# Grouping the optional slots of an expert loop by two behind eight certain ones, instead of by three behind five

**Profile.** One profiled execution on the slowest core, in us unless ns is written; L12 is line 12 of the kernel. 1 busy time (PEld: TensorE's weight loads), 2 busy tenths in 40 slices (PEclk: granted clock), 3 DMA queues, 4 the chain that ended last, 5 costly groups with the idle time before them and its releaser, 6 DMA issues.

```text
span 730.0 us, 13734 instructions
## 1 busy us (share of the span) xinstructions
PE 720.6 (99%) x4847; PEld 645.1 (88%) x4847; DVE 332.9 (46%) x548; ACT 278.8 (38%) x525; POOL 200.7 (27%) x234
## 2 busy tenths in 40 slices
PE   7999999999999999999999999999999999999997
PEld 6999999966799999999999988988988989889887
DVE  6787777658745545455465541211312213113121
ACT  5666666434235434355354433212123022031130
POOL 5766677402230220200000003115033042141242
PEclk9999999999999999999999999999999999999999
DMA  7687876243643454423342440000000000010001
GB/s 216 196 233 222 257 227 185 68 126 112 185 133 116 130 150 152 129 87 99 118 129 86 129 118 12 1 12 33 0 22 22 0 32 11 0 43 0 18 25 44
DMA packets 73057, 70.79 MB, mean 97 GB/s; under 512 B 20521, under 2 KB 61481, under 8 KB 73025
## 3 DMA queue, kind: packets, MB, share of 16 engines
q1 hardware_dynamic: 69952, 60.95, 28.5%
q0 software_dynamic: 3072, 9.44, 4.1%
HBM read 60.88 MB, written 9.49 MB: 96 GB/s over the span
## 4 chain that ended last, share of the span: by engine, by line
PE 96%; DVE 1%; issue 1%; DMA 1%; ACT 0%; ACTq 0%; SPq 0%; POOLq 0%; POOL 0%; DVEq 0%
PE bank L797 14%; PE bank L799 14%; PE bank L798 14%; PE b_a L797 10%; PE b_a L799 10%; PE b_a L798 10%; PE b_a L655 4%; PE bank L664 3%; PE bank L704 3%; PE bank L684 3%; PE bank L695 3%; PE bank L731 3%; PE b_a L731 2%; PE bank L675 1%; PE bank L646 1%; PE bank L815 1%
## 5 line engine op out<-in xcount | busy, mean ns | idle before, releaser
L614 POOL TENSOR_TENSOR p_lo<-prod,p_hi 128x512 fp32r<-128x512 f32 x42 | 54.0, 1285 | 333.2 <-ACT p_hi L1082 333.2
L1079 ACT COPY a_sb<-b_a 128x512 f32<-128x512 f32 x48 | 28.3, 589 | 218.2 <-PE bank L799 218.2
L1443 DVE TENSOR_TENSOR prod<-bank,a_sb 128x512 f32<-128x512 f32 x48 | 33.2, 691 | 165.7 <-ACT a_sb L1079 165.7
L1402 DVE SCALAR_TENSOR_TENSOR h_lo<-b_a,h_hi 128x432 fp32r<-128x432 f32 x64 | 38.8, 607 | 99.6 <-ACT h_hi L1033 99.6
L1033 ACT ACTIVATE h_hi<-b_a 128x432 fp32r<-128x432 f32 x64 | 34.1, 532 | 124.2 <-PE b_a L799 124.0
L1301 DVE TENSOR_TENSOR w_lo<-w_raw,w_hi 128x768 fp32r<-128x768 f32 x72 | 67.7, 956 | 5.5 <-ACT w_hi L999 1.2
L797 PE MATMUL bank<-h_hi,w_hi 128*128 128x432 f32 x192 | 69.8, 364 | 0.1
L797 PE MATMUL b_a<-x_hi,w_hi 128*128 128x432 f32 x192 | 69.0, 359 | 0.0
L799 PE MATMUL b_a<-x_hi,w_lo 128*128 128x432 f32 x192 | 68.7, 358 | 0.0
L798 PE MATMUL b_a<-x_lo,w_hi 128*128 128x432 f32 x192 | 68.7, 358 | 0.0
L798 PE MATMUL bank<-h_lo,w_hi 128*128 128x432 f32 x192 | 68.7, 358 | 0.0
(11 more groups left out here) (214 smaller groups left out, 1436.6 us busy)
## 6 DMA issues: line engine op xcount, KB each, us to landing
w_raw<-sets SPq DMA_DIRECT2D x80, 192.0 KB, 3.5
w_raw<-sets SPq DMA_DIRECT2D x40, 384.0 KB, 4.1
ring_all<-qkvf SPq DMA_DIRECT2D x24, 384.0 KB, 4.2
ring_fc<-qkvf SPq DMA_DIRECT2D x24, 192.0 KB, 3.9
ring_all<-qkvf SPq DMA_DIRECT2D x24, 192.0 KB, 3.4
x_recurrence<-x_all SPq DMA_DIRECT2D x24, 192.0 KB, 3.5
w_sb<-w_t SPq DMA_DIRECT2D x8, 512.0 KB, 4.8
wo_sb<-w_out SPq DMA_DIRECT2D x8, 192.0 KB, 4.7
```

The costliest lines, as they stand in the source:

```text
L614: pool.tensor_tensor(p_lo[:, f, :], prod[:, f % 2, :], p_hi[:, f, :].bitcast(F32), ALU.subtract).then_inc(pl_done, 1)
L1079: act.copy(a_sb[:, f % 2, :], b_a[f % 2][:]).then_inc(as_done, 1)
L1402: dve.scalar_tensor_tensor(out=h_lo[:, f % 2, 0:SW], in0=b_h[f % 2][:, 0:SW], scalar=0.0, in1=h_hi[:, f % 2, 0:SW].bitcast(F32), op0=ALU.m ...
L1443: dve.tensor_tensor(prod[:, f % 2, :], b_b[f % 2][:], a_sb[:, f % 2, :], ALU.mult).then_inc(pr_done, 1)
```

**Old kernel.**

| what | value |
|---|---|
| time, median of 3 | 732.15 us (731.8 to 732.44) |
| the profiled execution: time, span | 731.8 us, 730.0 us |
| PE, PEld (weight load) busy | 720.6 us, 645.1 us |
| DVE, ACT, POOL busy | 332.9, 278.8, 200.7 us |
| granted TensorE clock | 9 in each of 40 slices |
| matmuls b_a<-x_hi,w_hi 128x432 (24 in a slot) | 192, mean 359 ns |
| instructions in the profile | 13734 |

**Computes.**

```python
# attention: B, H, S, D = 4, 8, 768, 48; the rows are x (3072 x 384)
state = f[:, :, t, :, None] * state + einsum('bhd,bhe->bhde', k[:, :, t], v[:, :, t])
y[:, :, t] = einsum('bhd,bhde->bhe', q[:, :, t], state)
# experts: w1 (8, 384, 1024), w2 (8, 1024, 384)
expert_idx = argmax(xn @ en.T / tau, axis=1)
for e in range(8):
    mask = expert_idx == e
    h = maximum(x[mask] @ w1[e], 0.0)
    out[mask] = gate_w[mask, None] * (h @ w2[e])
# dense stage
a = x @ w1; b = x @ w2
return (a * b @ w3) @ w_out
```

**Change tried.** The first eight slots now always run, without a comparison: slots 0 to 4 as before, and slots 5 to 7 in a loop of their own. The slots behind them stand in groups of two instead of three, each group behind a comparison. The largest number of slots goes from 17 to 16, and the number of the groups that are compared stays four. The table of slots is one column shorter, and the body of a slot stands in the program of each of PE, ACT and DVE four times instead of three. On SP it stands twice in both.

```diff
--- before.py
+++ after.py
@@ -41,9 +41,7 @@
 SUB = (SW + P - 1) // P
 PITCH = 448
 MORE = (NTOK - 1) // SW
-FIRST = 5
-SERIES = 3
-SLOTS = FIRST + SERIES * -(-(E + MORE - FIRST) // SERIES)
+SLOTS = E + 2 * -(-((NTOK - 1) // SW) // 2)
 WN = KF * DM
 CHUNKS = 4
 RAW = 16 * (KF // CHUNKS + 1)
@@ -54,7 +52,7 @@
 GRP = 512
 NG = NTOK // GRP
 assert SW % 2 == 0 and SW <= 512 and GRP <= NTOK - SW
-assert SUB == BATCH and BATCHES == FIRST + 1 and (E - FIRST) % SERIES == 0 and all((t + 1) * SW <= (t + 1) * BATCH * P for t in range(E))
+assert SUB == BATCH and BATCHES <= E and all((t + 1) * SW <= (t + 1) * BATCH * P for t in range(E))
 FLOOR = -40.0
 CEIL = 60.0
 LEAST = 39.0
@@ -479,12 +477,12 @@
                 load_piece(e, c, t * KF + (KF + (c + 1) * KF // CHUNKS))
 
         slots = sp.value_load(t_count[0:1, 0:1], min_val=E, max_val=SLOTS)
-        with sp.Fori(0, FIRST) as t:
+        with sp.Fori(0, E) as t:
             slot(t)
-        with sp.Fori(0, (SLOTS - FIRST) // SERIES) as m:
-            with sp.If(m * SERIES + FIRST < slots):
-                with sp.Fori(0, SERIES) as u:
-                    slot(m * SERIES + FIRST + u)
+        with sp.Fori(0, (SLOTS - E) // 2) as m:
+            with sp.If(m * 2 + E < slots):
+                with sp.Fori(0, 2) as u:
+                    slot(m * 2 + E + u)
 
         for r in range(4):
             sp.wait_ge(stored[r], 16 * (NT // 4))
@@ -857,12 +855,14 @@
         slots = pe.value_load(t_count[0:1, 0:1], min_val=E, max_val=SLOTS)
         pe.wait_ge(w34_lo_done, KF - 2)
         slot(0, True)
-        with pe.Fori(1, FIRST) as t:
+        with pe.Fori(1, BATCHES - 1) as t:
             slot(t, True)
-        with pe.Fori(0, (SLOTS - FIRST) // SERIES) as m:
-            with pe.If(m * SERIES + FIRST < slots):
-                with pe.Fori(0, SERIES) as u:
-                    slot(m * SERIES + FIRST + u)
+        with pe.Fori(BATCHES - 1, E) as t:
+            slot(t)
+        with pe.Fori(0, (SLOTS - E) // 2) as m:
+            with pe.If(m * 2 + E < slots):
+                with pe.Fori(0, 2) as u:
+                    slot(m * 2 + E + u)
 
 
         def up(g, f, half):
@@ -1056,14 +1056,16 @@
                 split_w(t + 1, f)
 
         act.wait_ge(xT_pad, 1)
-        act.sem_inc(m0h_done, FIRST)
+        act.sem_inc(m0h_done, BATCHES - 1)
         slot(0, True)
-        with act.Fori(1, FIRST) as t:
+        with act.Fori(1, BATCHES - 1) as t:
             slot(t, True)
-        with act.Fori(0, (SLOTS - FIRST) // SERIES) as m:
-            with act.If(m * SERIES + FIRST < slots):
-                with act.Fori(0, SERIES) as u:
-                    slot(m * SERIES + FIRST + u)
+        with act.Fori(BATCHES - 1, E) as t:
+            slot(t)
+        with act.Fori(0, (SLOTS - E) // 2) as m:
+            with act.If(m * 2 + E < slots):
+                with act.Fori(0, 2) as u:
+                    slot(m * 2 + E + u)
 
 
         def split_m(g):
@@ -1352,10 +1354,10 @@
         link(dve.tensor_tensor(s_a, s_in, by_slot(rank_w), ALU.mult))
         link(dve.tensor_reduce(col(1), s_a, AXX, ALU.add))
         link(dve.tensor_scalar(t_expert[:], col(1), -1.0, float(E), ALU.mult, ALU.add))
-        link(dve.tensor_scalar(col(0)[:, 0:(SLOTS - E) // SERIES], slot_no[0:1, E:SLOTS:SERIES, 0], last_slot[0:1, E - 1:E], None,
+        link(dve.tensor_scalar(col(0)[:, 0:(SLOTS - E) // 2], slot_no[0:1, E:SLOTS:2, 0], last_slot[0:1, E - 1:E], None,
                                ALU.is_lt))
-        link(dve.tensor_reduce(col(1)[:, 0:1], col(0)[:, 0:(SLOTS - E) // SERIES], AXX, ALU.add))
-        dve.tensor_scalar(t_count[:, 0:1], col(1)[:, 0:1], float(SERIES), float(E), ALU.mult, ALU.add).then_inc(table_done, 1)
+        link(dve.tensor_reduce(col(1)[:, 0:1], col(0)[:, 0:(SLOTS - E) // 2], AXX, ALU.add))
+        dve.tensor_scalar(t_count[:, 0:1], col(1)[:, 0:1], 2.0, float(E), ALU.mult, ALU.add).then_inc(table_done, 1)
         dve.wait_ge(table_done, 1)
 
 
@@ -1422,14 +1424,16 @@
                 split_w(t + 1, f)
 
         dve.wait_ge(xT_pad, 1)
-        dve.sem_inc(m0l_done, FIRST)
+        dve.sem_inc(m0l_done, BATCHES - 1)
         slot(0, True)
-        with dve.Fori(1, FIRST) as t:
+        with dve.Fori(1, BATCHES - 1) as t:
             slot(t, True)
-        with dve.Fori(0, (SLOTS - FIRST) // SERIES) as m:
-            with dve.If(m * SERIES + FIRST < slots):
-                with dve.Fori(0, SERIES) as u:
-                    slot(m * SERIES + FIRST + u)
+        with dve.Fori(BATCHES - 1, E) as t:
+            slot(t)
+        with dve.Fori(0, (SLOTS - E) // 2) as m:
+            with dve.If(m * 2 + E < slots):
+                with dve.Fori(0, 2) as u:
+                    slot(m * 2 + E + u)
 
 
         def split_m(g):
```

**Forecast.** The prediction took TensorE to bound the kernel, busy 720.6 of 730.0 us. It summed 732.15 + 0.4 us for the extra skip and a little for code jumped over without having run to 732.8 us, range 731.4 to 735.0.

**Effect.** New time over old: 1.0075, so slower.

| | before | after |
|---|---|---|
| time, median of 5 runs beside each other | 731.8 us | 737.4 us |
| ratio (95% interval) | 1 | 1.0075 (1.0057 to 1.0092) |
| profiled execution: time, span | 731.8, 730.0 us | 737.74, 735.8 us |
| last matmul of the slots to the first of the dense stage, start to start | 1.01 us | 4.96 us |

The account below looks back on a forecast made before the run.

Parts of the forecast that it names:

- What bounds the kernel: Whole kernel: TensorE bounds it, busy 720.6 of 730.0 us, and the change adds or removes no matmul.
- Where the change acts: TensorE's loop code between the slots' last matmul and the groups' first, 1.01 us apart; other engines have microseconds in hand.
- The extra skip: TensorE's sequencer after the slots: four skips, not three; 0.73 us less about 0.3 for step and branch, about 0.4 us.
- The failed step: TensorE's skips after the slots: jumping over code that has not run adds only a little to the 0.4 us.
- The likeliest case: Skips after the slots cost about 0.4 us and a little: 732.8 us, time within 0.2% with chance 0.58.
- The named rival: New skips on TensorE's path may fetch one or two blocks, 1.4 us each: about 735.0 us; slower, chance 0.34.

**Why the prediction was wrong.**

- **What bounds the kernel: right.** TensorE had been said to bound it, with unchanged matmuls, and it ran 4847 of them in both.
- **Where the change acts: right.** The forecast put the change between the slots and the dense stage, in TensorE's loop code, and gave the other engines' longer loops nothing. It had read the sequencer's last branch in the kernel before as about 0.2 us long and ending just ahead of the matmul; the branch took 0.09 us and ended 0.16 us ahead, which changes nothing in the argument. With TensorE's loops alone put back into the kernel after, the time was 731.46 us, ratio 0.9995; with them alone put into the kernel before, 737.32 us, ratio 1.0082.
- **The extra skip: mis-sized.** It had been given 0.4 us, 0.73 for a skip less 0.3 for a step that falls away. Both terms held, at 0.75 and 0.28 us. What was missing is that the first jump takes 0.14 us more than the old ones even where it doesn't wait, and the other steps 0.1 more: the gap with four skips and no long wait is 1.74 us, and 1.71 in the shifted kernel, against 1.01 with three, so 0.7 us. This term alone left the time within 0.2% (with a short body behind the comparisons, 732.43 us, ratio 1.0007).
- **The failed step: the price of the first new jump.** The likeliest case gave the code that is jumped over without having run only "a little", so that its branch would take about 0.2 us like the others. That was read from the three skips of the kernel before, but those went over code that had just run. The first jump of the kernel after went over a slot of 144 matmuls that had not run, into code that was not yet loaded, and took 3.63 us.
- **The named rival had the mechanism, but too small and too unlikely.** It said that the target may have to be fetched and priced that at 1.4 us for each block, from the share that the queue's packets took. A packet's own time is not the wait. In the four kernels that waited the branch took 3.3 to 3.7 us: 1.0 us until the transfer started, 0.9 to 1.3 us for its packet, and 1.4 us behind it. The rival was also given no slow clock, and one or two blocks behind the 0.4 us give 734.0 to 735.4 us by its own terms, stated as about 735.0 with a chance of about a third. The time lay on its side, but beyond it.
- **What nobody counted: the clock.** Behind 4.6 us of idling TensorE's granted clock was 0.57 over the next 4 us, matmuls stood 0.43 us apart instead of 0.23, and the first 18 matmuls took 1.57 us longer. With a gap that left it idle for only 1.9 us it stayed at 1.00.

The main cause of the 5.6 us is the wait of that one jump. TensorE's sequencer reached it 1.42 us ahead of the last matmul of the slots and was held 3.63 us, so that it came free 2.20 us behind that matmul. The remaining steps of the four skipped groups took another 2.60 us, and 0.16 us later the dense stage began: a gap of 4.96 us instead of 1.01. Of the 3.95 us more, 0.73 are the extra skip, as the kernel with the short body shows, and 3.2 the wait. The lower clock behind the gap brought 1.57 us on top.

That the place of the jump decides is shown both ways. The same kernel with all its code moved by 22 matmuls that never run took 732.35 us, ratio 1.0 (0.9991 to 1.001), with a first branch of 0.34 us. A jump of a slot's length put between slots 4 and 5 of the kernel before took 0.34 us, and 3.31 us after the same shift. That the target must lie one block beyond what was loaded is worked out from counts of matmuls between transfers; it foretold both of these outcomes, but was tested at one length of jump only. So the loss is not the price of the grouping by two behind eight, it is the price of where the jump happened to fall.

The Trainium skill (Runtime: NRT & Kernel Launch, Instruction fetch mechanics) says that instructions come in blocks of 16 KiB, the next one while the current one runs, and that a taken branch to a target outside the loaded pages waits for a fetch. The traces agree: 0.28 MB in 17 transfers, a transfer within the wait and a second behind it where the jump that did not wait had one, and the exchange of the two jumps by a shift of the code.

What stays open: what the sequencer does in the 1.0 us ahead of the transfer and the 1.4 us behind it, and what exactly lowers the clock. The two kernels whose TensorE idled 4.35 and 4.60 us at the end of the slots showed the lower clock behind it; those that idled 1.9 us or less there, and the one that idled 2.04 us between slots 4 and 5, did not. No run lies between them.

**What to carry to other kernels.**

When a forward jump goes over code that has not run, take neither the price of old skips nor the length of a packet for it: look at where it stands in the blocks of code. Here a jump of more than a block took 0.34 or 3.3 to 3.6 us depending on 22 matmuls of code far ahead of it. A false comparison is best placed over a short body, or where the engine has a lead long enough to hide the wait; many skipped steps after it use that lead up at 0.75 us each on TensorE. A gap named "issue" on the bounding engine, or one put down to an engine whose release fits only roughly, is read best in that engine's own branch lines.

**What the runs showed of the hardware.**

- The step and the comparison of a skipped group took 0.75 us on TensorE. On ScalarE the same in the kernel before took 0.45 us: three of them from 429.28 to 430.64 us.
- A taken branch on TensorE took 0.21 to 0.25 us in the loops here when its target had run or was loaded, 0.34 to 0.35 us on the first jump over the never-run slot or the short body where it did not wait, and 3.3 to 3.7 us where, by the estimate of the blocks, the target lay two blocks on.
- The four long branches (3.63, 3.37, 3.75, 3.31 us) differ as their transfers do (1.16, 0.92, 1.30, 0.95 us): what is left is 2.4 to 2.5 us in each.
- Code that never runs can change the time: 22 matmuls in a branch never taken removed 5 us from one kernel (737.4 to 732.35) and added 2 us to another (731.83 to 733.76).
- Backward jumps of loops longer than a block did not wait: the loop of slots 1 to 4, of 156 matmuls, had branches of 83 to 215 ns, and from 233.95 to 349.66 us in the kernel after, three backward jumps of it and all of slot 4 included, the first instruction queue moved nothing.
